# Attention in cycles of one query tile for two heads: another order of each engine's work

### Which function is being tuned?

```python
# q, k, v: (2, 8, 768, 64); x = attention output as (1536, 512)
q_bits = einsum('bhsd,dk->bhsk', q, proj) > 0          # 6 bits, a bucket number; k alike
mask = q_bucket[:, :, :, None] == k_bucket[:, :, None, :]
scores = where(mask, q @ k.T / 8, -1e9)
scores = scores - max(scores, -1)
attn = exp(scores); attn = attn / (sum(attn, -1) + 1e-9)
x = attn @ v
logits = x @ phi                       # then a soft mixture of 8 experts on 32 slots
return (h - tanh(h)) @ w_out           # h = mixture @ w_in; all in float32
```

### Which lines change?

TensorE, VectorE and ScalarE go through cycles c of one query tile instead of steps of one unit. In a cycle TensorE makes the scores of units 2c-1 and 2c, transposes unit 2c-2, takes bits where there are any, weighs tile c-2, transposes output c-3 back, and transposes unit 2c-1. VectorE takes the maximum of unit 2c-1, copies unit 2c-2, takes the maximum of unit 2c, stages bits, keeps output c-3, takes the denominators of tile c-1, and copies unit 2c-1. ScalarE takes the exponential of unit 2c-1, copies unit 2c-2, takes the exponential of unit 2c, copies weighed tile c-2, copies unit 2c-1, and does one preparation. The bits are taken in cycles 2 and 4 of a pair.

```diff
--- before.py
+++ after.py
@@ -241,12 +241,16 @@
             p, r = divmod(u, UNITS)
             return p, r % 2, r // 2
 
-        def bits_step(w):
-
-            p, r = divmod(w, UNITS)
-            if r in (3, 7) and p + 1 < PAIRS:
-                return p + 1, (r - 3) // 4
+        def bits_in(c):
+
+            p, r = divmod(c, TILES)
+            if r in (2, 4) and p + 1 < PAIRS:
+                return p + 1, r // 2 - 1
             return None
+
+        def is_unit(u):
+            return 0 <= u < UNIT_ALL
+
 
         STEPS = CHUNKS * FT
 
@@ -488,13 +492,11 @@
                 act.wait_ge(bits_done, 2 * pair + h + 1)
                 act.activation(raw[0:D, 0, h], raw[0:D, 0, h], ACT.Copy, scale=SCALE).then_inc(q_scaled[h], 1)
 
-            def prepare(w):
-
-                p, r = divmod(w, UNITS)
-                for h in range(2):
-                    for n, what in enumerate((high_k, high_q, scale_q)):
-                        if p + 1 < PAIRS and r == 2 + 4 * h + n:
-                            what(p + 1, h)
+            def prepare(c):
+
+                p, r = divmod(c, TILES)
+                if p + 1 < PAIRS:
+                    (high_k, high_q, scale_q)[r % 3](p + 1, r // 3)
 
             def exp_unit(u):
                 _, h, _ = unit(u)
@@ -520,6 +522,8 @@
 
             def copy_ot(n):
                 act.wait_ge(pv_done, n + 1)
+                if n and n % LT == 0:
+                    act.wait_ge(x_written, n)
                 act.activation(xt[:, n % LT], ox[:, 0:P], ACT.Copy).then_inc(ot_copied, 1)
 
             def first_copy_qa(h):
@@ -540,14 +544,18 @@
                 high_q(0, h)
                 first_copy_qa(h)
                 first_query_masks(h)
-            for w in range(UNIT_ALL + 4):
-                if w < UNIT_ALL:
-                    exp_unit(w)
-                if w % 2 == 0 and w >= 4:
-                    copy_ot((w - 4) // 2)
-                if 1 <= w <= UNIT_ALL:
-                    copy_pt(w - 1)
-                prepare(w)
+            for c in range(OUT_ALL + 2):
+                if is_unit(2 * c - 1):
+                    exp_unit(2 * c - 1)
+                if is_unit(2 * c - 2):
+                    copy_pt(2 * c - 2)
+                if is_unit(2 * c):
+                    exp_unit(2 * c)
+                if c >= 2:
+                    copy_ot(c - 2)
+                if is_unit(2 * c - 1):
+                    copy_pt(2 * c - 1)
+                prepare(c)
 
 
             for n, (t0, t1) in enumerate(((0, 4), (4, TOK))):
@@ -764,18 +772,22 @@
                 dve.wait_ge(pt_written, 2 * u + 2)
                 dve.tensor_copy(pt[:, n % 2, h, PT_A:S], turned(u)[:, PT_A:S]).then_inc(pt_b, 1)
 
-            def step(w):
-                if w % 2 and w >= 5:
-                    keep_output((w - 5) // 2)
-                if w + 1 < UNIT_ALL:
-                    row_max(w + 1)
-                if 1 <= w <= UNIT_ALL:
-                    copy_pt(w - 1)
-                if w % 2 and bits_step(w):
-                    stage_bits(*bits_step(w))
-                if w % 2 == 0 and 2 <= w <= UNIT_ALL:
-                    denominators((w - 2) // 2)
-                    inverses((w - 2) // 2)
+            def cycle(c):
+                if is_unit(2 * c - 1):
+                    row_max(2 * c - 1)
+                if is_unit(2 * c - 2):
+                    copy_pt(2 * c - 2)
+                if is_unit(2 * c):
+                    row_max(2 * c)
+                if bits_in(c):
+                    stage_bits(*bits_in(c))
+                if c >= 3:
+                    keep_output(c - 3)
+                if 1 <= c <= OUT_ALL:
+                    denominators(c - 1)
+                    inverses(c - 1)
+                if is_unit(2 * c - 1):
+                    copy_pt(2 * c - 1)
 
             def first_masks(h):
 
@@ -790,11 +802,10 @@
                 first_masks(h)
                 low_q(h)
             dve.wait_ge(ones_set, 1)
-            row_max(0)
-
-            for w in range(UNIT_ALL + 4):
-                step(w)
-                if w == UNIT_ALL + 1:
+
+            for c in range(OUT_ALL + 3):
+                cycle(c)
+                if c == OUT_ALL + 1:
                     dve.wait_ge(lg_joined, joined_before[2 * PAIRS - 1])
                     dve.tensor_reduce(logits[:, TOK, :], lsum[:, 0:TOK - 1, :].rearrange("p t s -> p s t"), AX.X,
                                       ALU.max).then_inc(early_max, 1)
@@ -958,8 +969,8 @@
                 pe.wait_ge(k_loaded[h], 16 * (pair + 1))
                 if r:
                     pe.wait_ge(bits_staged, r)
-                if TILES * (pair - 1) + 2 * h > 0:
-                    pe.wait_ge(x_stored, TILES * (pair - 1) + 2 * h)
+                if TILES * (pair - 1) + 2 * h > 1:
+                    pe.wait_ge(x_stored, TILES * (pair - 1) + 2 * h - 1)
                 for g in range(4):
                     side, a = divmod(g, 2)
                     ins = pe.matmul(mb[32 * g:32 * g + 32, 0:HALF], proj32[:, :],
@@ -1031,20 +1042,24 @@
                         ins.then_inc(lg_made, 1)
                 pe.transpose(tile_back(n), xt[:, n % LT], ident[:, :]).then_inc(x_written, 1)
 
-            bits_before = [2 + sum(1 for w in range(2 * n + 4) if bits_step(w)) for n in range(OUT_ALL)]
-
-            def step(w):
-                if 2 <= w + 1 < UNIT_ALL:
-                    scores(w + 1)
-                if 1 <= w <= UNIT_ALL:
-                    turn_probs(w - 1)
-                if w % 2:
-                    if bits_step(w):
-                        take_bits(*bits_step(w))
-                    if 3 <= w < UNIT_ALL + 3:
-                        weigh((w - 3) // 2)
-                elif w >= 4:
-                    turn_output((w - 4) // 2)
+            bits_before = [2 + sum(1 for c in range(n + 4) if bits_in(c)) for n in range(OUT_ALL)]
+
+            def cycle(c):
+                for u in (2 * c - 1, 2 * c):
+                    if u > 1 and is_unit(u):
+                        scores(u)
+                if is_unit(2 * c - 2):
+                    turn_probs(2 * c - 2)
+                if bits_in(c):
+                    take_bits(*bits_in(c))
+                if 2 <= c <= OUT_ALL:
+                    weigh(c - 2)
+                if c >= 3:
+                    turn_output(c - 3)
+                if is_unit(2 * c - 1):
+                    turn_probs(2 * c - 1)
+                if c == OUT_ALL + 1:
+                    weigh(c - 2)
 
             def warm_up(n):
 
```

### Where does the old version spend its time?

The page is one execution under the profiler, slowest core; times in us unless marked ns, Lnnn a source line. Parts: engine busy times, 40 slices in busy tenths (PEclk is TensorE's granted clock), DMA queues, the critical chain, the costliest instruction groups (busy, mean ns, idle before and its releaser), DMA issues.

```text
span 456.4 us, 9725 instructions
## 1 busy us (share of the span) xinstructions
PE 443.9 (97%) x3491; PEld 356.4 (78%) x3491; DVE 341.9 (75%) x780; ACT 353.0 (77%) x677; POOL 162.2 (36%) x230
## 2 busy tenths in 40 slices
PE   8999999999999999999999999889999999999996
PEld 7788888898888888988988534355788888888885
DVE  4777677767867776777776576379999899979991
ACT  7787888878878888788776154188999999999961
POOL 4242551633515525245000010025455455535530
PEclk9999999999999999999999999989999999999999
DMA  8228329175283471842954999930000200020002
GB/s 310 74 56 307 101 46 348 38 231 182 47 316 83 120 274 40 278 141 48 394 226 162 378 422 421 419 157 0 2 0 1 93 1 2 0 93 0 1 1 92
DMA packets 23743, 67.37 MB, mean 148 GB/s; under 512 B 2704, under 2 KB 11792, under 8 KB 18576
## 3 DMA queue, kind: packets, MB, share of 16 engines
q1 hardware_dynamic: 23472, 66.60, 41.1%
q10 hardware_dynamic: 224, 0.16, 0.1%
HBM read 58.09 MB, written 3.15 MB: 134 GB/s over the span
## 4 chain that ended last, share of the span: by engine, by line
PE 91%; DMA 4%; DVE 2%; ACT 1%; issue 1%; SPq 0%; POOL 0%; DVEq 0%; ACTq 0%; POOLq 0%
PE b L1010 15%; PE b L995 14%; PE b L1200 10%; PE b L1201 10%; PE b L1202 10%; PE b L982 9%; PE b L983 7%; DMA ring_b<-in_w 4%; PE b L1118 3%; PE b L965 3%; PE b L1187 2%; PE b L1028 2%; PE b L1052 1%; PE b L1032 1%; PE b L1226 1%
## 5 line engine op out<-in xcount | busy, mean ns | idle before, releaser
L753 DVE TENSOR_REDUCE st<-b 128x1 f32<-128x768 f32 x96 | 91.4, 952 | 57.9 <-PE b L983 57.9
L465 POOL TENSOR_TENSOR uu<-uu,sq 128x256 f32<-128x256 f32 x94 | 70.8, 776 | 103.2 <-ACT uu L602 103.2
L508 ACT ACTIVATE probs<-b,st 128x768 f32<-128x768 f32 x96 | 95.0, 989 | 11.1 <-DVE st L756 7.9
L519 ACT ACTIVATE pt<-b 128x512 f32<-128x512 f32 x96 | 56.9, 592 | 36.2 <-PE b L995 36.2
L995 PE MATMUL b<-const,probs 128*128 128x128 f32 x576 | 78.8, 273 | 0.0
L1200 PE MATMUL b<-woh,gh 128*128 128x512 f32 x192 | 76.0, 396 | 0.0
L1201 PE MATMUL b<-wol,gh 128*128 128x512 f32 x192 | 75.2, 392 | 0.0
L982 PE MATMUL b<-kt,qt 96*128 96x384 f32 x192 | 74.1, 386 | 0.8 <-ACT probs L508 0.5
L995 PEld LDWEIGHTS b<-const,probs 128*128 128x128 f32 x576 | 66.6, 141 | 5.5 <-DVE pt L765 0.3
L426 POOL TENSOR_TENSOR kt<-raw,kt 64x256 fp32r<-64x256 f32 x48 | 33.8, 728 | 99.2 <-ACT kt L478 99.2
L983 PE MATMUL b<-kt,qt 128*128 128x384 f32 x192 | 65.3, 340 | 0.0
(11 more groups left out here) (132 smaller groups left out, 780.1 us busy)
## 6 DMA issues: line engine op xcount, KB each, us to landing
ring<-in_w SPq DMA_DIRECT2D x16, 1024.0 KB, 9.2
ring_b<-in_w SPq DMA_DIRECT2D x9, 1024.0 KB, 8.1
raw<-in_k SPq DMA_DIRECT2D x16, 384.0 KB, 4.3
raw<-in_q SPq DMA_DIRECT2D x16, 384.0 KB, 4.3
ring_n<-in_w SPq DMA_DIRECT2D x4, 1024.0 KB, 11.4
wo_raw<-in_w_out SPq DMA_DIRECT2D x4, 1024.0 KB, 9.6
win<-in_w_in SPq DMA_DIRECT2D x4, 1024.0 KB, 12.1
ring_x<-in_w SPq DMA_DIRECT2D x3, 1024.0 KB, 9.7
```

The lines of the kernel that those rows point to most:

```text
L465: ins = pool.tensor_tensor(uu[:, r, cols], uu[:, r, cols], sq[:, r, cols], ALU.mult)
L508: act.activation(probs[:, h].rearrange("p (a n) -> p a n", a=2), score[h][:, :].rearrange("p (a n) -> p a n", a=2)[:, :, 0:HALF], ACT.Exp, ...
L519: act.activation(pt[:, n % 2, h, 0:PT_A], turned(u)[:, 0:PT_A], ACT.Copy).then_inc(pt_a, 1)
L753: dve.tensor_reduce(neg, score[h][:, :].rearrange("p (a n) -> p a n", a=2)[:, :, 0:HALF], AX.XY, ALU.max, negate=True).then_inc(max_done, 1)
```

### How long did it take before?

| what | value |
|---|---|
| time, median of 3 | 458.38 us (458.24 to 458.42) |
| profiled execution: span | 456.4 us |
| TensorE busy, matmuls | 443.9 us (97%) |
| ScalarE busy | 353.0 us (77%) |
| VectorE busy | 341.9 us (75%) |
| stretch 150 to 170 us: TensorE, VectorE, ScalarE busy | 20.00, 14.69, 16.02 us |
| ScalarE copy of four blocks, L519, mean | 0.592 us |
| ScalarE copy of the weighed tile, L523, one | 0.28 us |
| ScalarE preparation, L484 and L489, one of each | 0.85 and 0.83 us |
| chain that ended last: TensorE, DMA, VectorE, ScalarE | 91%, 4%, 2%, 1% |

### Faster or slower?

The edit cost 2.1% of the run time.

The kernel after takes 467.2 us (median of 4 runs, 466.44 to 468.95) against 458.34 us before: 2.1% slower, ratio 1.0208, 95% interval 1.0184 to 1.0231. The forecast was 459.1 us, at most 463.6.

The account below looks back on a forecast made before the run. TensorE was taken to bound the kernel at 4.50 us a plain cycle, its work unchanged. Adding 0.7 us of gaps in 14 cycles with bits to 458.4 gave 459.1 us, range 457.3 to 463.6.

Parts of the forecast that it names:

- TensorE was the limit: Plain cycles: the chain of waits runs through TensorE without a gap, 4.50 us a cycle; the change removes no work.
- The change brought no gain, as forecast: Whole kernel: 459.1 us forecast against 458.4; chances faster 0.14, within 0.2% 0.44, slower 0.42.
- The second exponential was placed 3.9 us into the cycle: ScalarE: second exponential starts near 3.9 us, done near 5.1, before the scores reusing its bank start at 5.3.
- thin slack that is used up: ScalarE and VectorE, preparation every cycle: 0.1 us opens in each of 48 cycles, 463.9 us; slower had chance 0.42.
- everything fits, with 0.2 us to spare: ScalarE's exponentials, copies and preparation in the new cycle: 4.29 us of 4.50.
- 1.19 us from a maximum to its exponential: Both score units of a cycle: the exponential starts 1.19 us after its maximum's start, from the row 157.64 to 158.83.
- the first maximum was put 0.8 us after the scores' start: Start of the cycle: score units take 0.8 us each, so VectorE's first maximum starts near 0.8.
- a gap of about 0.05 us in 14 such cycles gives 0.7 us: Cycles with hash bits: staging ends near 4.45 us, TensorE reaches the output's transpose near 4.44; 0.7 us in all.
- stay as they are: Filling, draining and the stages behind: no change in time.

Follow-up runs that it names:

- the repaired order: Maximum read from PSUM and output's transpose moved behind the second transposes in cycles with bits, against the kernel after: 459.96 us, ratio 1.0039 to the kernel before.

### Why was the prediction wrong, point by point?

**The main cause.** The new order slows the kernel by 8.9 us. VectorE's 0.42 us copy between a cycle's two maxima, the staging of the hash bits and ScalarE's chain of exponential and copy leave no slack, and two waits then open gaps on TensorE. One is a small VectorE instruction on the path to every exponential, which waits for GpSimd; its delay reaches TensorE at the cycle's second transposes of probabilities and sometimes at the next scores. The other is the output's transpose, which waits for the staging of the bits in the same cycle. Reading the maximum from PSUM, which ends the first wait, gave back 4.5 us (462.69); moving the output's transpose behind the second transposes in the cycles with bits, which takes the second off the path, gave back 4.0 us (463.21); both gave back 7.2 us (459.96) and left 1.6 us of the loss.

**What held.** TensorE was the limit and its work stayed the same. The change brought no gain, as forecast: in the steady part even the repaired order takes 29.93 us for a pair of heads against 29.9. The second exponential was placed 3.9 us into the cycle and stands there undisturbed (scores at 221.92, exponential at 225.86 in the trace). The prediction's rival, thin slack that is used up, was named and priced at 463.9 us, with no trace row behind its 0.1 us a cycle; the stated range stopped at 463.6, short of the rival's own price. It was right that slack was the matter. It blamed ScalarE's preparation in every cycle; the runs show the wait behind GpSimd and the staging of the bits, on a path that had no slack to begin with. Whether the preparation costs anything of its own was not tested.

**The step that failed first: "everything fits, with 0.2 us to spare".** The prediction laid the new cycle out in time and took 1.19 us from a maximum to its exponential, from an undisturbed row, as a constant. It is not one. The small instruction between them takes 0.16 us alone, and in the trace of the kernel after it takes up to 0.71: 30 of 96 take over 0.25 us, and all together 10.2 us more than 0.16 each. In the kernel before it was so for 15 of 96, with 4.8 us in all, and up to 0.67 us; there the exponential had room, since ScalarE waited for its maxima only 7.9 us in the whole run, now 49.1 us. The term "a wait behind GpSimd of 0.1 to 0.55 us in a third of the exponentials" was missing from the sum, and the kind of wait can be seen in the trace of before. The Trainium skill, page "SBUF — State Buffer", section "Who interferes with whom", says that a VectorE instruction with two SBUF inputs contends with a GpSimd instruction that reads SBUF, and that the port pair over which the two contend is an exclusive lock. The traces agree: all 30 instances of over 0.25 us end 0.02 us after the end of a GpSimd piece, the one of 0.70 us from 202.23 at 202.93; with one SBUF input it took 0.22 us beside the same work; with GpSimd's pieces halved the longest fell to 0.47 us and the kernel took 463.84 us.

**The second step: the path that was never laid out.** The prediction followed the second exponential and forgot the first one's way to TensorE: exponential, ScalarE's copy of the first transposed unit, second transposes. In an undisturbed plain cycle, in the last pair of heads of the kernel after, that copy runs from 244.44 to 245.03, and TensorE, through with weighing and the output's transpose, starts the transposes at 245.18. Those 0.15 us are no slack: where TensorE plainly waited for the copy, it also started 0.14 us after the copy's end (204.54 to 204.68). So the slack was nothing, not 0.2 us, and the runs bear it out. With the maximum read from PSUM the small instruction takes 0.06 us more than alone, and such a cycle took 4.57 us instead of 4.50; where it was held up by 0.14 us, the six transposes took 0.14 us more. With the output's transpose behind the second transposes in every cycle, both maxima first and the maximum in PSUM, the second transposes waited 0.20 us for that copy and a plain cycle took 4.70 us. That kernel took 468.16 us, for the larger part because the bits then waited for VectorE to free their bank. Part of the error was a mis-sized term: the first maximum was put 0.8 us after the scores' start and starts 0.99 us after it (221.92 to 222.91), since the chain's spacing leaves out that the last matmul still runs when its successor has begun.

**The third step: "a gap of about 0.05 us in 14 such cycles gives 0.7 us".** This is the output's transpose waiting for the staging of the bits. The place was right, the size was not: taking this wait off the path brought 4.0 us, or 4.0 / 14 = 0.29 us a cycle. The size, too, was for the larger part the same missing term. In one such cycle of the kernel after TensorE stood for 0.34 us, and the small instruction ahead of the staging was 0.32 us late (0.48 instead of 0.16 us). With that wait gone, the maximum read from PSUM, the gap is 0.09 us in 13 of the 14 cycles, not far from 0.05, and moving the transpose then brought another 2.7 us (462.69 to 459.96), part of it because the moved transpose makes a cycle shorter in itself (4.46 us). So the two causes are not wholly separate: alone the edits gave 8.5 us in sum, together 7.2.

**Filling and draining.** They do not "stay as they are". In the chain of waits it is 20.38 - 14.66 = 5.72 us from the scores of unit 2 (the third unit) to the first weighing before and 22.57 - 15.87 = 6.70 us after, since VectorE's copy now stands ahead of the third maximum; the last two weighings start 3.70 us apart instead of 2.97. From the last weighing to the end it is 206.1 us before and 205.3 after, but this stretch lies anywhere from 204.8 to 207.8 us in the twelve profiled kernels, so the 0.8 us are no finding. About 1.0 us of filling and 0.4 us between first and last weighing make the remaining 1.6 us of the repaired order plausible; it was not taken apart further. That VectorE's copy between the maxima uses up the room, and not only TensorE's order, is shown by the kernel with both maxima ahead of it: 462.55 us, with even more time spent waiting behind GpSimd (15.1 us).

### What carries over to other kernels?

Where the limiting engine runs without a gap, a new order has little to win (here 4.46 us a cycle against 4.50 at best), and what it loses is decided by the slack of each path back to that engine: lay out all of them, one for each instruction at which the engine can wait, and compare arrival with arrival. Take a duration that stands on such a path with its longest instance, not its mean; a small instruction that another engine can hold up should be taken out of that engine's way (here one of its two inputs moved from SBUF to PSUM), or stand where there is room for it. An idle time of another engine may be the cushion that hides such waits.

### What did the runs show of the hardware that was not expected?

- A VectorE instruction on 128x2 elements takes 0.16 us alone and up to 0.71 us beside GpSimd's pieces of 0.72 us, and whenever it took over 0.25 us in the kernels before and after it ended 0.02 us after a piece; with its inputs split between SBUF and PSUM it takes 0.22 us throughout. With GpSimd's pieces cut to half the columns (0.45 us each) the longest took 0.47 us, for 13.1 us more of GpSimd's own busy time. Four times in the kernel after the instruction began and ended, at 0.16 us, while GpSimd was in its 1.16 us instruction on the bits (as at 213.24), so not every GpSimd instruction seems to hold it up. GpSimd's recorded spans are rough, and this was not tested.
- The idle time that the profile books ahead of a late group of matmuls is not the whole loss. The second transposes show 0.40 us of it at 204.68 and take 0.84 us instead of 0.70 in the chain: 0.54 us together, which is what the small instruction was over its 0.16 us (0.70 us).
- The order of the output's transpose changed a cycle even without any wait: 4.50 us before, and 4.46 with it behind the second transposes in the cycles with bits of the repaired kernel. Right behind weighing it is 4.50 us undisturbed, and 4.57 with the small instruction at 0.22 us.
